# Slot tiles turned by a transposing DMA in 16-bit halves instead of by TensorE

**Trace summary.** The page is one execution under the profiler, slowest core; times in us unless marked ns, Lnnn a source line. Parts: engine busy times, 40 slices in busy tenths (PEclk is TensorE's granted clock), DMA queues, the critical chain, the costliest instruction groups (busy, mean ns, idle before and its releaser), DMA issues.

```text
span 418.5 us, 8085 instructions
## 1 busy us (share of the span) xinstructions
PE 406.0 (97%) x2781; PEld 326.9 (78%) x2782; DVE 256.4 (61%) x430; ACT 194.8 (47%) x432; POOL 72.0 (17%) x115
## 2 busy tenths in 40 slices
PE   6898999999999999999999999999999999999997
PEld 2677777468888888888888878888888888888885
DVE  4898998699827326362128595666686646454352
ACT  1698997623736436553247554444434143213110
POOL 2687851020111100111210033100000000000000
PEclk9999999999999999999999999999999999999999
DMA  8995552434989924437130035300000000000012
GB/s 279 412 381 174 184 190 80 157 130 140 382 282 397 389 89 140 161 104 272 55 96 25 2 88 197 94 2 0 0 2 0 27 26 0 27 25 27 25 57 93
DMA packets 18334, 54.49 MB, mean 130 GB/s; under 512 B 2048, under 2 KB 2432, under 8 KB 18048
## 3 DMA queue, kind: packets, MB, share of 16 engines
q1 hardware_dynamic: 14432, 44.13, 29.2%
q0 software_dynamic: 2000, 6.56, 5.4%
q10 hardware_dynamic: 1872, 3.41, 2.1%
HBM read 40.46 MB, written 13.63 MB: 129 GB/s over the span
## 4 chain that ended last, share of the span: by engine, by line
PE 83%; DVE 6%; DMA 3%; ACT 3%; issue 2%; POOL 0%; SPq 0%; DVEq 0%; ACTq 0%; POOLq 0%
PE ps L1593 15%; PE ps L1595 15%; PE ps L1594 15%; PE ps L1738 8%; PE ps L1740 8%; PE ps L1739 8%; PE ps L1676 2%; PE ps L1617 2%; PE ps L1452 2%; DMA xin<-xd,slot_list 2%; PE ps L1433 2%; PE ps L1423 2%; DMA kfull<-k_full 2%; PE ps L1588 1%; ACT p L714 1%
## 5 line engine op out<-in xcount | busy, mean ns | idle before, releaser
L1738 PE MATMUL ps<-z_h,mix_h 128*128 128x512 f32 x144 | 56.9, 395 | 0.0
L1740 PE MATMUL ps<-z_h,mix_l 128*128 128x512 f32 x144 | 56.2, 390 | 0.0
L1739 PE MATMUL ps<-z_l,mix_h 128*128 128x512 f32 x144 | 56.2, 390 | 0.0
L1593 PE MATMUL ps<-w_h,hT_h 128*128 128x512 f32 x104 | 42.1, 405 | 0.2 <-DVE w_l L1081 0.2
L714 ACT ACTIVATE p<-s,nmax 128x120 f32<-128x120 f32 x96 | 36.5, 384 | 11.7 <-DVE nmax L948 11.7
L1081 DVE TENSOR_TENSOR w_l<-w_raw,w_h (+1 forms) x32 | 37.5, 1218 | 6.8 <-ACT w_h L765 6.8
L1595 PE MATMUL ps<-w_l,hT_h 128*128 128x512 f32 x104 | 40.7, 392 | 0.0
L1594 PE MATMUL ps<-w_h,hT_l 128*128 128x512 f32 x104 | 40.6, 390 | 0.0
L1593 PE MATMUL ps<-w_h,xT_h 128*128 128x512 f32 x96 | 38.6, 402 | 0.0
L1594 PE MATMUL ps<-w_h,xT_l 128*128 128x512 f32 x96 | 37.5, 391 | 0.0
L1595 PE MATMUL ps<-w_l,xT_h 128*128 128x512 f32 x96 | 37.5, 390 | 0.0
(11 more groups left out here) (266 smaller groups left out, 845.6 us busy)
## 6 DMA issues: line engine op xcount, KB each, us to landing
w_raw<-w SPq DMA_DIRECT2D x32, 512.0 KB, 6.2
mix_raw<-mix SPq DMA_DIRECT2D x6, 768.0 KB, 6.0
kfull<-k_full SPq DMA_DIRECT2D x8, 400.0 KB, 6.4
q_all<-q_t SPq DMA_DIRECT2D x6, 512.0 KB, 7.2
vpad<-v_pad SPq DMA_DIRECT2D x4, 768.0 KB, 8.7
xd<-x_sb SPq DMA_DIRECT2D x12, 256.0 KB, 2.9
ys<-y_sb ACTq DMA_DIRECT2D x12, 256.0 KB, 2.0
out<-o SPq DMA_DIRECT2D x11, 256.0 KB, 2.0
```

Of the source, the lines that this page charges most:

```text
L1593: pe.matmul(ps[:, bank, :], a_h[:, k, :], w_h[:, n, :], start=(k == 0), stop=False)
L1738: pe.matmul(ps[:, i, :], w_h, zh, start=(jb == 0 and m == 0), stop=False)
L1739: pe.matmul(ps[:, i, :], w_h, zl, start=False, stop=False)
L1740: mm = pe.matmul(ps[:, i, :], w_l, zh, start=False, stop=(jb == TPB - 1 and m == 1))
```

**Old kernel.**

| quantity | value |
|---|---|
| median of 3 runs | 420.52 us (419.88 to 421.08) |
| span of the profiled execution | 418.5 us |
| TensorE matmul busy | 406.0 us, 97% |
| VectorE busy | 256.4 us, 61% |
| ScalarE busy | 194.8 us, 47% |
| GpSimd busy | 72.0 us, 17% |
| slot transposes, L1588 | 52 of 270 to 329 ns, started from 75.0 to 216.1 us |
| `xT_h` by ScalarE, L769 | 12, median 591 ns |
| `xT_l` by VectorE, L1128 | 12, mean 691 ns |
| store of `y_sb`, 256 KB, issue to landing | 2.0 us |
| chain that ended last | TensorE 83%, VectorE 6%, DMA 3%, ScalarE 3% |

**Reference program.**

```python
for b in range(B):                      # B, S, D, E, F = 2, 768, 512, 8, 1024
    for s in range(S):
        e = ...                         # expert of this token, or the one of the token before
        p = softmax(logits[b, s])
        h = np.maximum(x[b, s] @ w1[e], 0.0)
        out[b, s] = p[e] * (h @ w2[e])
```

**Modification.** For tiles 6 and later, GpSimd copies the low and the high 16-bit halves of `xin` apart into `halves`, ScalarE issues one transposing DMA from `halves` to `xinT` (which lies over `xin`), and GpSimd joins the halves into `xT_raw` (which lies over `xT_l`). ScalarE and VectorE then make `xT_h` and `xT_l` from SBUF. Tiles up to 5 are turned by TensorE as before. In tiles with mixing units, the units now come ahead of the rounding of x and of the split of w1.

```diff
+FIRST_TURNED = 6
+        xinT = nc.alloc_sbuf_tensor_at("xinT", [P, 2 * KD, P], u16, offset=at[0])
         xin = sb("xin", [P, DM])
         xT_h = sb("xT_h", [P, KD, P], f32r)
+        xT_raw = nc.alloc_sbuf_tensor_at("xT_raw", [P, KD, P], f32, offset=at[0])
         xT_l = sb("xT_l", [P, KD, P], f32r)
...
         x2_1 = nc.alloc_sbuf_tensor_at("x2_1", [P, DM], f32, offset=at[0])
+        halves = nc.alloc_sbuf_tensor_at("halves", [P, 2, DM], u16, offset=at[0])
...
-            with pool.Fori(4, n3 + 3) as t:
+            def join_slots(t):
+                pool.wait_ge(xin_in, t * 16 + 16)
+                pool.sem_inc(passed_pool, 1)
+                pool.tensor_copy(halves[:, :, :], xin[:, :].bitcast(u16).rearrange("p (c h) -> p h c", h=2)).then_inc(halves_set, 1)
+                pool.wait_ge(halves_in, t * 16 - 16 * (FIRST_TURNED - 1))
+                pool.wait_ge(m1_done, t + 1)
+                pool.sem_inc(passed_pool, 1)
+                pool.tensor_copy(xT_raw[:, :, :].rearrange("p k n -> p (k n)").bitcast(u16).rearrange("p (k n h) -> p h k n", k=KD, h=2),
+                                 xinT[:, :, :].rearrange("p (h k) n -> p h k n", h=2)).then_inc(xTf_ready, 1)
+
+            with pool.Fori(4, FIRST_TURNED) as t:
                 pool.wait_ge(xTf_ready, t)
                 pool.sem_inc(passed_pool, 1)
                 load_slots(t)
+            with pool.Fori(FIRST_TURNED, n3 + 3) as t:
+                pool.wait_ge(xTf_ready, t)
+                pool.sem_inc(passed_pool, 1)
+                load_slots(t)
+                join_slots(t)
...
+            def turn_slots(t):
+                act.wait_ge(halves_set, t - FIRST_TURNED + 1)
+                if not isinstance(t, int):
+                    act.sem_inc(passed_act, 1)
+                act.dma_start_transpose(out=xinT[:, :, :], in_=halves[:, :, :].rearrange("p h c -> p (h c)")).then_inc(halves_in, 16)
+
+            def xT_round(t):
+                act.wait_ge(xTf_ready, t + 1)
+                act.activation(xT_h[:, :, :], xT_raw[:, :, :], ACT.Copy).then_inc(xTf_h, 1)
...
-            def slot_tile(t, units=False):
+            def slot_tile(t, units=False, turned=True):
                 hT_copy(t)
+                if turned:
+                    turn_slots(t + 2)
                 split(t, w2_raw, w2_h, w2_in, w2_hi)
                 relu(t + 1)
-                xT_copy(t + 2)
-                split(t + 2, w1_raw, w1_h, w1_in, w1_hi)
+                if not turned:
+                    xT_copy(t + 2)
                 if units:
                     for i in range(PER):
                         unit(t * PER + i)
+                if turned:
+                    xT_round(t + 2)
+                split(t + 2, w1_raw, w1_h, w1_in, w1_hi)
                 y_copy(t)
...
+            def xT_rest(t):
+                dve.wait_ge(xTf_h, t + 1)
+                dve.tensor_tensor(xT_l[:, :, :], xT_raw[:, :, :], xT_h[:, :, :].bitcast(f32), ALU.subtract).then_inc(xTf_taken, 1)
...
-            def slot_tile(t):
+            def slot_tile(t, turned=True):
                 transpose_h(t)
                 product1(t + 1, place_of(t + 1))
-                transpose_slots(t + 2)
+                if not turned:
+                    transpose_slots(t + 2)
                 product2(t, place_of(t))
```

More of the change, by code:

```diff
@@ L41 @@
 MIX = 3
+assert EARLY == FIRST_TURNED - 2
 assert PER * UNITS == NU and UNITS < NS_MIN - 2 and F == SW * DM
@@ L106, in program @@
     f32, f32r, i32, u32 = mybir.dt.float32, mybir.dt.float32r, mybir.dt.int32, mybir.dt.uint32
-    bf16, fp16 = mybir.dt.bfloat16, mybir.dt.float16
+    bf16, fp16, u16 = mybir.dt.bfloat16, mybir.dt.float16, mybir.dt.uint16
     ACT, ALU, AX = mybir.ActivationFunctionType, mybir.AluOpType, mybir.AxisListType.X
@@ L354, in program @@
         xTf_ready, xTf_taken = sem("xTf_ready"), sem("xTf_taken")
+        halves_set, halves_in = sem("halves_set"), sem("halves_in")
         m1_done, m2_done = sem("m1_done"), sem("m2_done")
@@ L863, in _ @@
             with act.Fori(2, EARLY) as t:
-                slot_tile(t, units=True)
+                slot_tile(t, units=True, turned=False)
             n3 = act.value_load(table[0:1, N_TILES, 0:1], min_val=NS_MIN - 3, max_val=NS - 3)
@@ L1129, in xT_copy, with hT_copy @@
                                   xT_h[:, :, :].bitcast(f32), ALU.subtract).then_inc(xTf_taken, 1)
-            def hT_copy(t, halves=range(2)):
-                for c in halves:
+            def xT_rest(t):
+                dve.wait_ge(xTf_h, t + 1)
+                dve.tensor_tensor(xT_l[:, :, :], xT_raw[:, :, :], xT_h[:, :, :].bitcast(f32), ALU.subtract).then_inc(xTf_taken, 1)
+            def hT_copy(t, parts=range(2)):
+                for c in parts:
                     dve.wait_ge(hT_hi, t * 2 + (c + 1))
@@ L1261, in chosen, with slot_tile @@
                 dve.tensor_tensor(p_sel[:, :], r_s[:, :], r_si[:, :], ALU.mult).then_inc(chosen_done, 1)
-            def slot_tile(t, units=False):
+            def slot_tile(t, units=False, turned=True):
                 hT_copy(t)
                 split(t, w2_raw, w2_h, w2_l, w2_hi, w2_split)
-                xT_copy(t + 2)
-                split(t + 2, w1_raw, w1_h, w1_l, w1_hi, w1_split)
+                if not turned:
+                    xT_copy(t + 2)
                 if units:
@@ L1270, in slot_tile @@
                         unit(t * PER + i)
+                if turned:
+                    xT_rest(t + 2)
+                split(t + 2, w1_raw, w1_h, w1_l, w1_hi, w1_split)
             def turned(n):
@@ L1698, in mix_product @@
                 mm.then_inc(mm_ready, 1)
-            with pe.Fori(2, n3 + 1) as t:
+            with pe.Fori(2, EARLY) as t:
+                slot_tile(t, turned=False)
+            with pe.Fori(EARLY, n3 + 1) as t:
                 slot_tile(t)
```

**Predicted.** The prediction took the GpSimd path, 13.1 us a tile against TensorE's 11.8, as the bound from tile 6: 6 us lost on five tiles, net of 3.1 gained, plus 3 us, 423.5 us, range 416.5 to 446.

**After the run.** The edit cost 2.6% of the run time.

The kernel takes 431.47 us (median of 5, 429.54 to 432.67) against 420.52 us before: ratio 1.026, 95% interval 1.0238 to 1.0282. It is 11 us slower. The profile is of the fastest of the five; its span is 9.3 us above the one before.

What follows compares the result with a forecast made beforehand.

Steps and rivals of the forecast that it cites:

- the side: Whole kernel: slower at chance 0.53, against 0.37 for faster and 0.10 for no change.
- the stretch: 130 to 230 us, where TensorE runs the expert layer without a gap; the change was to act there.
- another cause: From tile 6: gather, split, transposing DMA and join take 13.1 us a tile, against TensorE's shortened turn of 11.8 us.
- The gain: seven tiles without their 0.44 us of transposes, 3.1 us: TensorE, tiles 6 to 12: four transposes go per tile, 7 x 0.44 = 3.1 us, to 417.4 if nothing new waits.
- A transposing DMA of 6 us (range 3.7 to 8): Halves to xinT, 256 KB as 1,024 pieces of 256 bytes: 3.7 to 8 us, likeliest 6; no row gave it.
- the ring through GpSimd: Gather, split, transposing DMA, join; next gather waits for the join: 7.1 us plus the DMA, 13.1 a tile.
- The forecast loss of 1.2 us on each of five tiles: TensorE, the five tiles that slack does not cover: about 1.2 us lost each, 6 in all.
- the slack that its own terms leave: TensorE's 6.4 us of other work after product 1 hides join 1.0, ScalarE 0.6, VectorE 0.7; said to cover two tiles.
- the strongest way to the other side: Transposing DMA near the gather's 3.7 us: 10.8 us a tile for the GpSimd path, everything hidden, 417.4 us.
- ScalarE held until the halves are ready, so that w2's split comes late: At a change of expert, ScalarE can hand the w2 splits over late; no size of its own, included in the range.

**Why the prediction was wrong.**

The main cause of the 11 us is that the new path puts DMAs that TensorE must wait for beside the 2 MB weight loads of a change of expert: with 8 MB of these loads cut, 9.5 of the 11 us went. The prediction forecast the side (slower) and the stretch, but it said 423.5 us, plus 3, for a measured plus 11, and it gave another cause. The side was right by luck, since the loss that it was added up from did not occur.

- **The gain: seven tiles without their 0.44 us of transposes, 3.1 us: held, about as sized.** TensorE's turn of one tile, undisturbed, went from 12.27 to 11.78 us, so 3.4 us are there to be had. With the weight loads cut and the transposing DMAs issued by SyncE instead of ScalarE the kernel was 0.44% faster than before, 1.8 us. The rest went to two stretched turns (12.1 and 12.5 us) and a last turn 0.9 us longer, of which 0.3 is a wait and the rest has no cause that a run shows.
- **A transposing DMA of 6 us (range 3.7 to 8), with gather and store as the nearest rows: wrong, and the step that the sum hung on.** With it the ring through GpSimd (gather, split into halves, transposing DMA, join) was to take 13.1 us a tile and to fall behind TensorE. Undisturbed the DMA lands after 2.8 us (median of seven), the ring takes 10.7 us and keeps ahead of TensorE's 11.8. The forecast loss of 1.2 us on each of five tiles did not occur; TensorE lost nothing at tile 11. Its last turn, with tile 12, is 0.8 us longer, but it is so too (0.9) where no join of the ring was late. The sum was loose as well: 13.1 less 11.8 is 1.3, and the slack that its own terms leave, 6.4 - 1.0 - 0.6 - 0.7 = 4.1 us, covers three tiles and not two. What the prediction gave as the strongest way to the other side, a DMA of 3.7 us with everything hidden, had the ring right (10.8 us) and the time wrong, because it treated a landing as a constant of the transfer.
- **What it left out: contention.** The DMA of tile 6, issued 1.2 us after the first of four loads of 512 KB, landed after 9.3 us; that of tile 10, issued 4.8 us after such a set and 2.3 us after a load of 1 MB, after 7.6. The first made TensorE wait for 4.4 us. With 8 MB of loads cut these two took 3.1 and 5.8 us, the second still beside the 1 MB. The ratio fell from 1.026 to 1.0033, which is 9.5 us, while the kernel before did not move (0.9999). Turn by turn, the profiles with and without the loads differ by 6.3 us at tile 6, 0.8 at tile 7, 1.6 at the w2 split of the third expert and 0.7 at tile 10. A warning stood in the trace before: the gather's landing had a median of 3.7 and a maximum of 7.6 us, and the prediction used the median. The 7.6 is that of tile 6, the first tile of the new path; in the kernel after it was 7.2, and 5.5 with the loads cut. In the kernel before TensorE had slack for it.
- **Moving one set of loads did not mend it.** With the w2 loads (the second weight) held until the DMA had landed, that DMA took 3.8 us at most, but the next tile's gather took 6.5 us beside them, and TensorE waited 3.5 us for w1's split (the first weight's) instead of 4.4 for x. That kernel took 429.65 us.
- **ScalarE held until the halves are ready, so that w2's split comes late, "which the range includes": right in kind, left out of the sum, about 3 us.** ScalarE stands at the DMA until the halves are ready, then issues for 1.3 us, and reads its two branch values only after that. The w2 split began 3.1 us after the rounding of h in place of 0.6, and TensorE waited 2.6 us. ScalarE's timeline before and after, and VectorE's after:

```profile
176.02 3.90 ACT L765 ACTIVATE w_h<-w_raw 128x1024 fp32r<-128x1024 f32 x4 [0.60 <-issue]
```

```profile
183.71 3.90 ACT L787 ACTIVATE w_h<-w_raw 128x1024 fp32r<-128x1024 f32 x4 [3.08 <-issue]
```

```profile
184.96 5.24 DVE L1118 TENSOR_TENSOR w_l<-w_raw,w_h  x4 [3.50 <-ACT w_h L787]
```

About 0.6 of the 2.6 us is VectorE's: the first of its four parts took 1.83 us beside GpSimd's join, the others 1.21. With the DMAs moved to SyncE the wait was 0.4 us; by the ratios the move was worth 3.7 us with the loads in place (and the w2 loads held) and 3.2 us with them cut.

So 9.5 us for the loads and 3.2 for ScalarE's queue, less 1.8 of gain, make 10.9 us; these are differences between successive kernels, so that they add up confirms nothing. Part of the 9.5 is clock: beside the wait of 2.6 us, which both have, the same turn took 16.27 us with the loads and 14.66 without. In the first TensorE had had an earlier stall of 4.4 us, and its granted clock was down to 0.81 over this stretch; in the second it was 1.00. These are the windows of the kernel after and of the kernel after with the loads cut (length, then busy time and count of TensorE's matmuls, its weight loads, VectorE, ScalarE and GpSimd; last the granted clock, DMA share and GB/s):

```profile
184.00:193.00 9.00, 6.42 (x22) 4.90 (x21) 7.89 (x7) 6.07 (x8) 4.45 (x4) 0.81 0.18 53
```

```profile
177.00:186.00 9.00, 6.42 (x30) 4.97 (x29) 7.54 (x7) 6.37 (x8) 4.34 (x4) 1.00 0.12 34
```

Equal busy time, 22 matmuls against 30. In the chain of waits eight matmuls of the first ran at steps of 0.40 to 0.43 us in place of 0.23, the lower level of 1.2 GHz. What of the clock is due to the earlier stall and what to this one no run separates. The clock can fall with the loads cut too: of ten executions of that kernel five took 419.7 to 421.0 us with a mean granted clock of 0.999 (the profiled one among them), and five 422.0 to 423.2 with 0.995 or 0.996. Those five have no trace; some of the 3.2 us may be clock. Two things stay open. A plain copy in place of the transposing DMA brought the kernel to 427.59 us, and how much of these 4 us is real is not known, as the profiles differ by 1.1. And whether w1's split put ahead of the rounding of x would close the last 3 us of stall with full loads was not tried.

**What to carry to other kernels.**

When work goes from an engine to a DMA, cost the DMA by the traffic that will run beside it, not by its median landing (here 2.8 us alone, 9.3 beside 2 MB of loads): list what else is issued in that microsecond, above all loads that wait for the same event as the new transfer. Read the maximum of the landing row as well as its median, and ask which slack has hidden it so far. An issue that has to wait belongs on a queue whose engine has no other urgent work, since everything in order behind it is held too.

**What the runs showed of the hardware.**

The transposing DMA was nearly as good as a copy: 256 KB in 16-bit elements from SBUF to SBUF landed in 2.8 us, a plain one in 2.3. The Trainium skill (Advanced Engine Details and Errata, X-Bar Transpose (TRN2)) states that transpose DMAs on TRN2 are as fast as regular ones; these runs agree within 0.5 us of landing. Issuing cost more: 1.28 us of ScalarE's queue against 0.50. Beside weight loads both were slow: 9.3 and 8.0 us for the same tile.

GpSimd's copies were not free for VectorE. In the kernel after, a split of w1 beside the copy into halves took 5.47 us for its four parts, where a split of w2 without such a copy took 4.63, and the copy took 1.43 us in place of 1.04:

```profile
128.43 4.63 DVE L1118 TENSOR_TENSOR w_l<-w_raw,w_h  x4 [1.96 <-ACT w_h L787]
...
165.04 5.47 DVE L1118 TENSOR_TENSOR w_l<-w_raw,w_h  x4 [1.01 <-ACT w_h L787]
```

```profile
166.87 1.43 POOL L680 COPY halves<-xin 128x1024 uint16<-128x1024 uint16 x1 [2.59 <-DMA xin<-xd,slot_now]
```

The Trainium skill (SBUF — State Buffer, SBUF: two separate sides) has VectorE operations with two SBUF inputs and GpSimd operations that read SBUF take turns at one shared port pair; the rows above fit that: one of the four parts took 2.06 us, the others 1.22. It matters where TensorE waits for the parts. With the weight loads cut and the transposing DMAs on SyncE, TensorE's longest wait for a weight split, 0.4 us, came with one part at 2.33 us, beside a join of 1.88.
